# Row sums of attention spread through a DRAM scratch, and a new order of the low parts in token mixing

### Which function is being tuned?

```python
scores = scale * np.matmul(q, k.transpose(0, 1, 3, 2))      # 4 x 8 heads, 576 x 576, head_dim 64
scores = np.where(mask, scores, -1e9)                        # blocks of 64, block-causal
attn = np.exp(scores - np.max(scores, axis=-1, keepdims=True))
attn = attn / (np.sum(attn, axis=-1, keepdims=True) + 1e-09)
out = np.matmul(attn, v)
x = out.transpose(0, 2, 1, 3).reshape(B, S, H * D)           # 4 x 576 x 512
x = moe(x)            # mix with the row before, relu(xk @ w_k)^2 @ w_v, sigmoid gate
u = x + (relu(x.T @ w_tok1) @ w_tok2).T                      # token mixing
out = u + relu(u @ w_ch1) @ w_ch2                            # channel mixing
```

### What does the change do?

The spread by TensorE is gone. One matmul a pair turns the sums into 9 rows of 128 (`turn_sums`), VectorE takes the reciprocal of those, and SyncE writes them to DRAM in three DMAs, waits for them to land, and reads each head's 576 values back to 64 partitions in two DMAs. The tile that they land in (`SPREAD`) is single, so the read also waits until both parts of the pair before are kept. `keep_front` moves from the end of the odd step to the even step of the next pair. In token mixing, VectorE's splits of the second group's x move behind the low parts AL.

```diff
+            def inverses(it, s):
+                pair = it * 2 + s
+                sp.wait_ge(rinv_done, pair + 1)
+                for h in range(2):
+                    sp.dma_start(inverse[s, h, 0:4 * P].rearrange("(i q) -> i q", q=P),
+                                 RINV[4 * h:4 * h + 4, :]).then_inc(inverse_out, 16)
+                sp.dma_start(inverse[s:s + 1, :, 4 * P:S], RINV[8:9, :].rearrange("p (h q) -> p h q", h=2)).then_inc(inverse_out, 16)
+                sp.wait_ge(inverse_out, pair * 48 + 48)
+                sp.wait_ge(x_front_done, pair * 3 + XF_FREE)
+                sp.wait_ge(x_back_done, pair + XB_FREE)
+                for h in range(2):
+                    sp.dma_start(SPREAD[final(it, s)][DH * h:DH * h + DH, :],
+                                 inverse[s, h:h + 1, :].to_broadcast([DH, S])).then_inc(spread_in, 16)
...
-            with sp.Fori(1, PAIRS // 2) as it:
-                for s in range(2):
-                    values(it - 1, s)
-                    next_keys_queries(it, s)
+            with sp.Fori(2, PAIRS // 2) as it:
+                values(it - 1, 0)
+                next_keys_queries(it, 0)
+                inverses(it - 2, 1)
+                values(it - 1, 1)
+                next_keys_queries(it, 1)
                 sp.wait_ge(wb_in, it * 32)
                 weights(it)
+                inverses(it - 1, 0)
+            values(PAIRS // 2 - 1, 0)
+            inverses(PAIRS // 2 - 2, 1)
+            values(PAIRS // 2 - 1, 1)
             for s in range(2):
-                values(PAIRS // 2 - 1, s)
+                inverses(PAIRS // 2 - 1, s)
...
+            def turn_sums(it, s):
+                pair = it * 2 + s
+                pe.wait_ge(exp_done, pair * 9 + 9 + E_FREE)
+                pe.wait_ge(x_front_done, pair * 3 + XF_FREE)
+                nc.tensor.matmul(PS[0:9, 6, 3 * P:4 * P], SUM[:, s, 0:9], IDF[:, :], start=True, stop=True).then_inc(sums_turned, 1)
...
                     turn(it, head, i)
                     if more and i < chunks(head):
                         scores(*ahead(it, head), i)
+                    if head % 2 == 0 and i == 3:
+                        turn_sums(it, head // 2)
                     if head % 2 and i == 5:
-                        spread(it, head // 2, False)
                         weigh(it, head // 2, True)
-                        spread(it, head // 2, True)
                     if before and i in (2, 3):
                         weigh(*before, False, i + 1)
...
             def inverse_sums(it, s):
                 n = it * 2 + s + 1
-                dve.wait_ge(exp_done, n * 9 + E_FREE)
-                nc.vector.tensor_scalar(SUMG[:, s, 0:9], SUM[:, s, 0:9], 1e-9, 0.0, ALU.add, ALU.add,
-                                        accum_out=SUMG[:, s, 9:10]).then_inc(guard_done, 1)
+                dve.wait_ge(sums_turned, n)
+                if later(it) or s:
+                    dve.wait_ge(inverse_out, n * 48 - 48)
+                nc.vector.tensor_scalar(SUMG[0:9, :], PS[0:9, 6, 3 * P:4 * P], 1e-9, None, ALU.add).then_inc(guard_done, 1)
                 dve.wait_ge(guard_done, n)
-                nc.vector.reciprocal(RINV[:, s, 0:9], SUMG[:, s, 0:9]).then_inc(rinv_done, 1)
+                nc.vector.reciprocal(RINV[0:9, :], SUMG[0:9, :]).then_inc(rinv_done, 1)
...
                 dve.wait_ge(pv_done, pair * 2 + 1 + PV_FREE)
-                dve.wait_ge(spread_kept, pair * 2 + 1 + SK_FREE)
+                dve.wait_ge(spread_in, pair * 32 + 32)
...
                     maximum(*ahead(it, head), 0)
                     maximum(*ahead(it, head), 1)
                 if head % 2 == 0:
-                    inverse_sums(it, s)
+                    if before:
+                        keep_front(*before)
                     if not last:
                         split_part(it + 1, s, 0)
                 if more:
                     maximum(*ahead(it, head), 2)
                     maximum(*ahead(it, head), 3)
                 if head % 2 == 0:
+                    inverse_sums(it, s)
                     if not last:
                         split_part(it + 1, s, 1)
                     if before:
...
-                if head % 2 and not (last and head == 3):
-                    keep_spread(it, s, 0)
-                    keep_spread(it, s, 1)
-                    keep_front(it, s)
...
             for n in range(8):
                 m = n % 2
-                if n == 2:
-                    dve.wait_ge(u_ready, 8)
-                    split_x(1, range(4))
-                if n == 4:
-                    dve.wait_ge(u_ready, 16)
-                    split_x(1, range(4, GCH))
                 dve.wait_ge(a_hi, n + 1)
                 nc.vector.scalar_tensor_tensor(out=AL[:, m, :], in0=PS[:, m, :], scalar=0.0, in1=AH[:, m, :].bitcast(F32),
                                                op0=ALU.max, op1=ALU.subtract).then_inc(a_lo, 1)
+                if n == 3:
+                    dve.wait_ge(u_ready, 8)
+                    split_x(1, range(4))
+                    dve.wait_ge(u_ready, 16)
+                    split_x(1, range(4, 5))
+                if n == 5:
+                    split_x(1, range(5, GCH))
```

More of the change, by code:

```diff
@@ L144, in program @@
         SUM = at("SUM", o + 1536, [2, 10])
[L145 to L152, removed]
+        EIGHTH = at("EIGHTH", o + 1632, [1])
+        SUMG = at("SUMG", o + 1664, [P])
+        RINV = at("RINV", o + 2176, [P])
+        assert o + 2688 <= 212800
+        SPREAD = [at("SPREAD", R + 11264, [S]), at("SPREAD_LAST", TOK + 10240, [S])]
         POFF = [0, 128, 384, 768]
@@ L166, in program @@
         guard_done, rinv_done = sem("guard_done"), sem("rinv_done")
-        spread_ready, spread_kept = sem("spread_ready"), sem("spread_kept")
+        sums_turned, sums_kept = sem("sums_turned"), sem("sums_kept")
+        inverse_out, spread_in = sem("inverse_out"), sem("spread_in")
+        inverse = nc.dram_tensor("inverse", (2, 2, S), F32, kind="Internal").ap()
         t_ready, pt_ready, pv_done = sem("t_ready"), sem("pt_ready"), sem("pv_done")
@@ L196, in program @@
         G_FREE = 1
-        SK_FREE = 1
         A_FREE = 1
@@ L283, in _ @@
             weights(0)
-            with sp.Fori(1, PAIRS // 2) as it:
-                for s in range(2):
-                    values(it - 1, s)
-                    next_keys_queries(it, s)
+            for s in range(2):
+                values(0, s)
+                next_keys_queries(1, s)
+                if s:
+                    inverses(0, 0)
+            sp.wait_ge(wb_in, 32)
+            weights(1)
+            with sp.Fori(2, PAIRS // 2) as it:
[4 more added lines that the diff above has]
+                next_keys_queries(it, 1)
                 sp.wait_ge(wb_in, it * 32)
                 weights(it)
+                inverses(it - 1, 0)
+            values(PAIRS // 2 - 1, 0)
+            inverses(PAIRS // 2 - 2, 1)
+            values(PAIRS // 2 - 1, 1)
             for s in range(2):
-                values(PAIRS // 2 - 1, s)
+                inverses(PAIRS // 2 - 1, s)
             sp.wait_ge(tok_zero, 2)
@@ L361, in turn @@
                 pe.wait_ge(exp_done, count(it, head, min(i, 4)) + 1 + E_FREE)
[L363 to L366, removed]
+                pe.wait_ge(pt_ready, n - 1 + PT_FREE)
                 if i < 4:
@@ L396, in weigh @@
                     pe.wait_ge(v_in[s], it * 32 + 32)
-                    pe.wait_ge(x_front_done, pair * 3 + XF_FREE)
+                    pe.wait_ge(guard_done, pair + 1)
                     i = 2
@@ L627, in keep_front @@
                 src = PS[:, 6, 0:2 * HT].rearrange("p (h n) -> p h n", h=2)
-                by = RF[final(it, s)][:, :].rearrange("p (h n) -> p h n", h=2)
+                by = SPREAD[final(it, s)][:, 0:2 * HT].rearrange("p (h n) -> p h n", h=2)
                 if s == 0:
@@ L641, in keep_back @@
                 dve.wait_ge(pv_done, pair * 2 + 2 + PV_FREE)
-                dve.wait_ge(spread_kept, pair * 2 + 2 + SK_FREE)
                 first = place_of(it) + (SLOT if s == 0 else 2 * SLOT + GUARD) + 1
-                nc.vector.tensor_tensor(XU[:, bass.ds(first, HT)], PS[:, 7, 0:HT], RBK[:, :],
+                nc.vector.tensor_tensor(XU[:, bass.ds(first, HT)], PS[:, 7, 0:HT], SPREAD[final(it, s)][:, 2 * HT:S],
                                         ALU.mult).then_inc(x_back_done, 1)
@@ L710, in _ @@
             dve.sem_inc(x_back_done, XB_FREE)
-            dve.sem_inc(spread_kept, SK_FREE)
             step(0, 0, None, False)
@@ L782, in _ @@
             mix(0)
-            keep_spread(PAIRS // 2 - 1, 1, 0)
-            keep_spread(PAIRS // 2 - 1, 1, 1)
             keep_front(PAIRS // 2 - 1, 1)
```

### What does the profiler show before the change?

The page is one execution under the profiler, slowest core; times in us unless marked ns, Lnnn a source line. Parts: engine busy times, 40 slices in busy tenths (PEclk is TensorE's granted clock), DMA queues, the critical chain, the costliest instruction groups (busy, mean ns, idle before and its releaser), DMA issues.

```text
span 856.4 us, 15520 instructions
## 1 busy us (share of the span) xinstructions
PE 822.5 (96%) x5424; PEld 752.1 (88%) x5424; DVE 394.0 (46%) x737; ACT 269.9 (32%) x691; POOL 290.3 (34%) x217
## 2 busy tenths in 40 slices
PE   2999999998899999999999969999999999999998
PEld 2777887786889898989898969999999999999998
DVE  6777787775755455545467253121222312122220
ACT  1677767776332323232220412220100102010010
POOL 5767877872544433443443970000000000000000
PEclk9999999999899999999999969999999999999999
DMA  9465556640200000000003400000000000000000
GB/s 212 109 167 137 139 140 158 168 113 15 85 1 0 0 0 0 0 0 0 0 0 147 148 1 0 0 1 1 37 0 37 0 23 13 0 37 0 37 0 37
DMA packets 27427, 42.03 MB, mean 49 GB/s; under 512 B 3216, under 2 KB 14224, under 8 KB 27408
## 3 DMA queue, kind: packets, MB, share of 16 engines
q1 hardware_dynamic: 27408, 41.79, 17.7%
HBM read 37.06 MB, written 4.72 MB: 49 GB/s over the span
## 4 chain that ended last, share of the span: by engine, by line
PE 84%; DVE 6%; issue 4%; ACT 2%; DMA 2%; SPq 1%; DVEq 0%; POOL 0%; ACTq 0%
PE PS L331 70%; PE PS L412 4%; PE PS L374 3%; PE PS L351 3%; DMA KR<-in_kT 2%; PE PS L386 2%; PE PS L519 2%; DVE NMAX L588 2%; DVE QS L571 1%; DVE XSH L775 1%; ACT PR L863 1%; ACT PT_LAST L880 1%; SPq L256 1%; DVE XSL L777 0%; ACT PT_ODD L880 0%
## 5 line engine op out<-in xcount | busy, mean ns | idle before, releaser
L976 ACT ACTIVATE HH<-PS 128x384 fp32r<-128x384 f32 x72 | 35.4, 492 | 239.1 <-PE PS L331 239.1
L331 PE MATMUL PS<-UH,C_HI 128*128 128x384 f32 x288 | 96.2, 334 | 0.0
L331 PE MATMUL PS<-UL,C_HI 128*128 128x384 f32 x288 | 96.2, 334 | 0.0
L331 PE MATMUL PS<-UH,C_LO 128*128 128x384 f32 x288 | 96.2, 334 | 0.0
L331 PE MATMUL PS<-HL,C_HI 128*128 128x384 f32 x288 | 96.2, 334 | 0.0
L331 PE MATMUL PS<-HH,C_LO 128*128 128x384 f32 x288 | 96.2, 334 | 0.0
L331 PE MATMUL PS<-HH,C_HI 128*128 128x384 f32 x288 | 96.2, 334 | 0.0
L828 DVE SCALAR_TENSOR_TENSOR HL<-PS,HH 128x384 fp32r<-128x384 f32 x72 | 40.1, 557 | 120.2 <-ACT HH L976 120.2
L351 PE MATMUL PS<-KH,QS 128*128 128x128 f32 (+1 forms) x192 | 71.4, 379 | 15.3 <-DVE IDR L702 15.1
L588 DVE TENSOR_REDUCE NMAX<-PS 128x1 f32<-128x128 f32 (+2 forms) x144 | 71.0, 514 | 27.5 <-PE PS L351 17.9
L982 POOL TENSOR_TENSOR K2L<-RB,K2H 128x384 fp32r<-128x384 f32 x48 | 49.3, 1027 | 75.9 <-ACT K2H L931 75.9
(11 more groups left out here) (118 smaller groups left out, 1946.4 us busy)
## 6 DMA issues: line engine op xcount, KB each, us to landing
QR<-in_qT SPq DMA_DIRECT2D x32, 288.0 KB, 4.3
KR<-in_kT SPq DMA_DIRECT2D x32, 288.0 KB, 5.4
C_RAW<-in_w_c SPq DMA_DIRECT2D x2, 3072.0 KB, 10.8
VB<-in_v SPq DMA_DIRECT2D x16, 256.0 KB, 2.7
out<-XU SPq DMA_DIRECT2D x5, 768.0 KB, 3.3
WKR_RAW<-in_w_kr SPq DMA_DIRECT2D x8, 384.0 KB, 5.7
WV_RAW<-in_w_v SPq DMA_DIRECT2D x8, 256.0 KB, 5.7
T_RAW<-in_w_t SPq DMA_DIRECT2D x8, 128.0 KB, 2.2
```

What stands on the lines that cost most here:

```text
L331: last = nc.tensor.matmul(o, a, b, start=start and i == 0, stop=stop and i == n - 1)
L976: nc.scalar.activation(HH[:, f, :], PS[:, f % 3, 0:TILE], ACT.Relu).then_inc(h_hi, 1)
```

### What were the times without the change?

| what | value |
|---|---|
| median of 3 runs | 859.15 us |
| profiled execution, its own time | 858.25 us |
| its span | 856.4 us |
| busy TensorE / VectorE / ScalarE / GpSimd | 822.5 / 394.0 / 269.9 / 290.3 us |
| TensorE in 81 to 105 us (two pairs of attention) | 23.69 of 24.00 us, granted clock 1.00 |
| TensorE waiting for IDR (L702), once | 15.1 us |
| TensorE waiting for AL (L812), once | 7.1 us, ends at 503.19 us |
| chain of waits, 503.19 to 590 us | TensorE only |
| all other waits of TensorE together | 6.8 us |

### What happened to the run time?

Change in run time: +5.6%.

The changed kernel takes 906.17 us (median of 4 runs, 902.43 to 906.5) against 857.64 us for the kernel before (median of 4 runs, 855.37 to 859.19): the ratio is 1.056, with a 95% interval from 1.052 to 1.060. It is slower by about 49 us.

What follows compares the result with a forecast made beforehand. TensorE was taken to set attention's time (busy 23.69 of 24.00 us). Six two-pair rounds cost 47 us, the first pair 3, the last three pairs give back about 5: attention grows about 45 us, kernel 902 us, range 878 to 928.

Steps and rivals of the forecast that it cites:

- The loop and its sum: Attention: a loop through the DMA queue makes two pairs take 31.7 us (14.7, and 17 with weights) against 23.8.
- the landing of the writes: Attention, SyncE's queue: loads drain about 10.3 us after V's issue with weights; the writes land perhaps 1 us after that.
- the end of the reads' landing: Attention: the second read is issued 0.65 us after the writes land and lands 2.6 us after its issue.
- the next issue of V: Attention: keeping the front part (about 1 us), turning the sums and the last weighing (0.80 us) come first, 2.4 us.
- The saving of the matmuls: Attention, TensorE: removing the spreading matmuls saves 25.9 us, or 1.6 us a pair, and a few us of waits.
- the last three pairs: End of attention: with no Q and K to load, these pairs give back about 5 us.
- other side: Attention: small writes land early, the round trip fits within a pair, about 835 us; faster by over 0.5% had chance 0.12.
- the token mixing change gives nothing: Token mixing: no gain, since TensorE's 7.1 us wait for AL ends before the first group's mixing, where the order stays.
- the twelve rounds: Attention: six rounds of two pairs each, 31.7 us against 23.8, cost 47 us.
- the first pair: Start of attention: this pair costs 3 us.

### Why was the prediction right, and where it was wrong?

**The main cause.** The changed kernel is 49 us slower because reading the reciprocal sums back through DRAM closes a loop: V is issued after a pair's last weighing, the writes of the sums stand behind V, Q, K and weights in the same queue, the reads wait for the writes to land, VectorE waits for the reads before it keeps the front part, and TensorE waits for that before it turns the next sums and does the next last weighing. With the five DMAs and the wait for them left out, the kernel took 848.7 us instead of 906.2: the loop costs 57.5 us. With the same DMAs issued and nobody waiting for them it took 849.9 us, so it is not the traffic. Beside the kernel before with token mixing alone (849.6 us), which differs from the changed kernel in attention only, the changed kernel is 56.5 us slower, about the size of the loop; the gain of 7.4 us in token mixing makes 49 of it. With nothing changed but the order in SyncE's queue (Q and K, V, the inverse sums, weights) it took 846.6 us: the place in the queue decides.

**The loop and its sum: right in kind, a little short.** The prediction said that rounds of 14.7 us and, with weights, 17 us would replace two pairs in 23.8 us. They took 14.9 to 16.2 us and 17.8 to 18.4 us, 33.6 us for two where 31.7 were forecast. In the round of 91 to 110 us, with weights, the landing of the writes was sized nearly rightly (11.5 us after V's issue, forecast 11.3). From there to the end of the reads' landing it took 3.8 us where 3.3 were forecast, and from the end of the reads' landing to the next issue of V 3.2 us where 2.4 were forecast. In this last stretch the last weighing took 1.29 us instead of 0.80, and turning the sums 0.59 us, where it takes 0.32 us in the kernel with the new queue order: TensorE's granted clock there was 0.50, after a wait of 4.6 us, and 0.86 on average from 40 to 250 us, where it was 1.00 before. The prediction named no cost of the clock. The Trainium skill (TensorE: Matmul & The Clock Gate, HAM oscillation) tells of matmuls that run at the low clock after each wait for a DMA; the trace agrees in these rows.

**The saving of the matmuls: mis-sized, and then lost.** The prediction took their 25.9 us of listed time as saved: in its sum for the last three pairs (5 us given back), and in full for its other side ("the kernel takes about 835 us"). Taken out of the kernel before, with their two copies, they gave 14.2 us (849.6 to 835.4 us). TensorE's busy time fell by 18.0 us only, and its idle time grew by 3.7 us. And the changed kernel did not get even that. Without any round trip it stood at 848.7 us, 13.3 us above that kernel: the new way in which the sums are turned and inverted, together with VectorE's new order, eats the saving. TensorE is busy 5.9 us longer there, most of it the matmuls that turn the sums, and idle 8.9 us longer; its wait for ScalarE's copies grew from 8.3 to 17.8 us. On VectorE the reciprocal went from 0.21 to 0.94 us a pair, 11.6 us over the kernel, with 128 values a partition in place of 9. How much of the wait is due to that and how much to keeping the front part between two maxima is open; no run separates them.

**Token mixing: wrong.** The step "the token mixing change gives nothing" failed. TensorE's wait of 7.1 us before 503.19 us was taken to lie ahead of the first group's first mixing; four mixings, which are the whole first half of that group, stand ahead of it in the chain. So it lies before the second half, where VectorE split x for the second group first and made the low parts after; the change turns that order round. The new order alone made the kernel 7.4 us faster (849.6 against 857.0 us): the wait is gone, and the granted clock from 488 to 510 us is 1.00 where it was 0.73. The error was to read a chain from its wait onward and not the few us ahead of it.

**Why the total still came out at 906 against 902 us.** Attention grew by 56.5 us (849.6 to 906.2 us, both with the new token mixing), and 45 were forecast. By its terms: the twelve rounds cost 56.2 us where 47 were forecast; the first pair, forecast at 3 us, cost nothing by the issue of V behind it (at 40.95 us, 41.38 us before); and the last three pairs, forecast to give back 5 us, gave back nothing, since the kernel's loss at the thirteenth issue of V (55.4 us, 242.79 against 187.41 us with token mixing alone) is already that of the end. Token mixing gave 7.4 us where nothing was forecast. So the loss in attention was 11.5 us larger, and 7.4 us of that were made up elsewhere: that the total is off by only 4 us is in part luck. The range did not need it; without the gain in token mixing the kernel would stand at about 914 us, inside 878 to 928. The prediction's 45 us on its own 859.15 us would give 904 us; its 902 is not explained.

The 57.5 us of the loop fit the total in another way: from 857.0 us, token mixing -7.4, the spreading matmuls gone -14.2, the new turning, inversion and order +13.3, the loop +57.5. These are differences of successive runs and add up to 906.2 us by construction.

**The other side.** The prediction gave 0.12 to the case that the round trip fits into a pair's time since small writes do not wait behind the loads. In this queue they do wait: with Q and K issued ahead of the writes, 3.5 to 4.6 us pass from the end of their issue to the reads' issue; with Q and K placed ahead of V, 1.2 to 2.3 us. The Trainium skill (DMA: Bandwidth & Descriptors, Two DMAs through the same engine are not ordered) says that descriptors in one queue of one DMA engine start in order; these numbers agree. The case was within reach by reordering, and then gave 846.6 us, not 835.

**What cut the loop.** Each link cut by itself gave a part: weights behind the inverse sums 894.5 us, the sums turned behind the last weighing, without TensorE's wait for the kept front part, 887.3 us, the inverse sums ahead of Q and K 890.4 us (with a new wait of 3 us a pair for K). Keeping the outputs a step later, with a doubled tile, gave 866.0 us, and with Q and K ahead of V 850.2 us. The best is the changed kernel with the new queue order, 846.6 us, ratio 0.987 (0.985 to 0.990) to the kernel before, of which about 7.4 us are token mixing. The kernel before with the new token mixing and without any spreading, which leaves out the normalization, stood at 835.4 us, so a cheaper spreading than both has up to 11 us left to win; it was not tried.

### What carries over to other kernels?

Before a result is sent through a DMA queue that also carries loads, follow the queue once round: what is issued ahead of it, what releases that, and whether this release waits for the result itself; if so, the round trip and all loads ahead of it are paid in series, and the order of issue is the first thing to change. Matmuls that are taken off a busy engine can be worth much less than their listed time, so measure that first by leaving them out (here 14.2 of 25.9 us). And when a wait is placed in a loop with halves and groups, count the iterations ahead of it in the chain before saying which one it belongs to.

### What did the runs show of the hardware?

- VectorE's reciprocal of the same 1152 values takes 0.94 us as 128 values on each of 9 partitions and 0.21 us as 9 values on each of 128: turning the small tile to fewer partitions made it four times as dear.
- VectorE's casts of 128x512 in token mixing took 0.42 us alone and up to 2.61 us while GpSimd worked through its splits of the weights from 478 to 508 us; at their durations alone (0.42 us for a cast, 0.69 us for a subtraction) the four casts and four subtractions ahead of the low parts would take about 4.4 us by an estimate, where they took 14.2 us. That TensorE's wait of 7.1 us would then have been short is argued, not shown. The Trainium skill (SBUF — State Buffer, Who interferes with whom) describes a port pair that the two engines share and that a cast can hold or wait for; the trace agrees with it, but no run moved GpSimd's work away.
- Three small writes to DRAM and two reads of 144 KB back, with only V issued right ahead of them, are issued from 101.72 us on and have landed at about 108.1 us (6.4 us; VectorE wants them at 109.0 us); behind V, Q, K and weights the same took 97.19 to 106.7 us (9.5 us).
- TensorE's granted clock was 0.50 in the 2 us after a wait of 4.6 us (107.80 to 109.80 us), and 20 matmuls took 1.29 us there that take 0.80 us at 1.00.
